# Attention front end: earlier rounding of queries and keys, GpSimd ordered after VectorE, new order at the edge to the channel MLP

**Profiler page.** How to read it: one execution, slowest core, us unless ns; L and a number is a source line. 1 busy time by engine, 2 the same in 40 slices (tenths; PEclk the granted TensorE clock), 3 DMA queues, 4 the chain that set the end, 5 groups by cost and what they waited for, 6 DMA issues and landing times.

```text
span 1029.9 us, 18136 instructions
## 1 busy us (share of the span) xinstructions
PE 1011.4 (98%) x7731; PEld 905.8 (88%) x7731; DVE 389.6 (38%) x690; ACT 290.9 (28%) x580; POOL 188.0 (18%) x159
## 2 busy tenths in 40 slices
PE   7999999999999999999999999999999999999998
PEld 5999899888989999999899999777899999999997
DVE  4697887882241321322313213555121212121211
ACT  4765565563331111111111112353111111111110
POOL 2552635567910000000000000044100000000000
PEclk8999999999999999999999999999999999999999
DMA  5322242433601010010010210675101010101000
GB/s 163 109 74 74 74 119 70 137 114 109 189 1 62 1 61 1 1 61 0 0 61 0 68 33 1 183 254 215 33 3 59 3 60 2 59 2 60 3 29 31
DMA packets 47649, 66.34 MB, mean 64 GB/s; under 512 B 22432, under 2 KB 23392, under 8 KB 47456
## 3 DMA queue, kind: packets, MB, share of 16 engines
q1 hardware_dynamic: 45856, 59.10, 18.4%
q10 hardware_dynamic: 1728, 6.29, 1.7%
HBM read 46.51 MB, written 18.87 MB: 63 GB/s over the span
## 4 chain that ended last, share of the span: by engine, by line
PE 91%; DVE 4%; POOL 3%; ACT 1%; issue 1%; DMA 0%; SPq 0%; DVEq 0%; ACTq 0%; POOLq 0%
PE mlp_hid L984 11%; PE mlp_hid L982 11%; PE mlp_y L997 11%; PE mlp_y L998 11%; PE mlp_hid L983 11%; PE mlp_y L996 11%; PE num L316 3%; PE kv L302 3%; PE proj L273 2%; PE proj L275 1%; PE proj L274 1%; PE mlp_turn_in L967 1%; PE four L322 1%; PE tok_y L1261 1%; PE pt L288 1%; PE four L325 1%
## 5 line engine op out<-in xcount | busy, mean ns | idle before, releaser
L1096 DVE SCALAR_TENSOR_TENSOR mlp_h_lo<-mlp_hid,mlp_h_hi 128x384 fp32r<-128x384 f32 x168 | 93.6, 557 | 466.5 <-ACT mlp_h_hi L1028 466.5
L982 PE MATMUL mlp_hid<-mlp_ut_hi,mlp_w_hi 128*128 128x384 f32 x672 | 229.7, 342 | 2.4 <-POOL mlp_w_lo L944 2.4
L984 PE MATMUL mlp_hid<-mlp_ut_hi,mlp_w_lo 128*128 128x384 f32 x672 | 227.1, 338 | 0.0
L983 PE MATMUL mlp_hid<-mlp_ut_lo,mlp_w_hi 128*128 128x384 f32 x672 | 226.0, 336 | 0.0
L1028 ACT ACTIVATE mlp_h_hi<-mlp_hid 128x384 fp32r<-128x384 f32 x168 | 82.6, 492 | 505.1 <-PE mlp_hid L984 505.1
L998 PE MATMUL mlp_y<-mlp_w_hi,mlp_h_lo 128*128 128x512 f32 x504 | 199.4, 396 | 0.0
L997 PE MATMUL mlp_y<-mlp_w_lo,mlp_h_hi 128*128 128x512 f32 x504 | 199.1, 395 | 0.0
L996 PE MATMUL mlp_y<-mlp_w_hi,mlp_h_hi 128*128 128x512 f32 x504 | 197.4, 392 | 0.3 <-DVE mlp_h_lo L1096 0.2
L944 POOL TENSOR_TENSOR mlp_w_lo<-mlp_w_raw,mlp_w_hi 128x1024 fp32r<-128x1024 f32 x26 | 61.7, 2394 | 409.8 <-DVE tok_x_lo L1316 396.5
L982 PEld LDWEIGHTS mlp_hid<-mlp_ut_hi,mlp_w_hi 128*128 128x128 f32 x672 | 126.6, 188 | 8.3 <-issue 2.6
L983 PEld LDWEIGHTS mlp_hid<-mlp_ut_lo,mlp_w_hi 128*128 128x128 f32 x672 | 126.6, 188 | 5.3
(11 more groups left out here) (123 smaller groups left out, 1162.4 us busy)
## 6 DMA issues: line engine op xcount, KB each, us to landing
mlp_u<-u_scratch SPq DMA_DIRECT2D x12, 768.0 KB, 4.6
mlp_w_raw<-in_w_mlp SPq DMA_DIRECT2D x14, 512.0 KB, 4.5
mlp_w_raw<-in_w_mlp ACTq DMA_DIRECT2D x12, 512.0 KB, 7.4
v<-in_v SPq DMA_DIRECT2D x16, 320.0 KB, 3.7
qk<-in_kT SPq DMA_DIRECT2D x16, 288.0 KB, 4.3
qk<-in_qT SPq DMA_DIRECT2D x16, 288.0 KB, 4.2
u_scratch<-x_all SPq DMA_DIRECT2D x4, 1152.0 KB, 6.4
x_scratch<-mlp_u SPq DMA_DIRECT2D x5, 768.0 KB, 3.5
```

The lines of the kernel that those rows point to most:

```text
L982: nc.tensor.matmul(out, w_hi[:, j, col], hi, start=(c == 0), stop=False)
L983: nc.tensor.matmul(out, w_hi[:, j, col], lo, start=False, stop=False)
L984: last = nc.tensor.matmul(out, w_lo[:, nf - 1 - j, col], hi, start=False, stop=(c == DC - 1))
L1096: nc.vector.scalar_tensor_tensor(out=h_lo[:, j % 2, :], in0=hid[j % 2][:, 0:BT], scalar=0.0, in1=h_hi[:, j % 2, :], op0=ALU.max, op1=ALU.s ...
```

**Timings so far.**

| what | value |
|---|---|
| time, median of three runs | 1030.07 us |
| profiled execution, its own time | 1031.78 us |
| its span | 1029.9 us |
| granted TensorE clock, mean over the span | 0.993 |
| TensorE busy (matmul) | 1011.4 us, 98% |
| VectorE busy | 389.6 us, 38% |
| ScalarE busy | 290.9 us, 28% |
| GpSimd busy | 188.0 us, 18% |
| the chain that ended last | TensorE 91%, VectorE 4%, GpSimd 3%, ScalarE 1% |

**Task.**

```python
# q, k, v: [4, 8, 576, 64], w_phi: [64, 128], all float32
def phi(x):
    proj = x @ w_phi
    proj = proj - max(abs(proj), axis=-1)
    return concatenate([exp(proj), exp(-proj)])
kv = einsum('bhsf,bhsd->bhfd', phi(k), v); z = phi(k).sum(axis=2)
x = (phi(q) @ kv) / (phi(q) @ z + 1e-6)            # -> [4, 576, 512]

u = x + real(fft(fft(x, axis=1), axis=2))          # Fourier mixing
un = (u - mean) / sqrt(var + 1e-6)
x = u + relu(un @ w_ch1) @ w_ch2                   # 512 -> 2048 -> 512
u = x + token_mlp(x)                               # 576 -> 256 -> 576
out = u + relu(u @ w2_ch1) @ w2_ch2                # 512 -> 1536 -> 512
```

**Modification.**

- Loads: the queries and keys of a pair are loaded one iteration sooner than its values (`load` becomes `load_qk` and `load_v`).
- Rounding: ScalarE rounds keys and queries of the pair `k+3` together in the last slot of step `k`, where it rounded those of `k+2` in slots 2 and 4.
- Folds: GpSimd's fold of a pair waits for VectorE's sum and even fold of the same pair, where it waited for the pair's result. ScalarE's and VectorE's roundings of the two folds (`act_fold`, `dve_low`) move together.
- Adds: GpSimd's three adds per batch move from steps 3, 3 and 0 (of four) to steps 3, 0 and 1, ahead of the fold in the first two.
- The edge: VectorE's fold of pair 14 goes to the last slot of step 15; GpSimd waits for the normalised block ahead of weight chunks 0 and 1; chunk 2 is split ahead of the adds of batch 2, which all come after the attention; the last batch's pieces are given out as 0 to 2 behind the second matmul of chunk 0, 3 and 4 behind that of chunk 1, and 5 to 10 between the first matmuls of chunks 2 and 3.

```diff
@@ -214,11 +214,13 @@
         return four[(len(PIECES) * b + i) % 2]
 
 
-    def load(sp, p):
+    def load_qk(sp, p):
         if p.n >= 2:
             sp.wait_ge(qk_split, 2 * p.n - 2)
         sp.dma_start(qk[:, p.parity, KEY], dram["kT"][p.n]).then_inc(k_loaded[p.parity], 16)
         sp.dma_start(qk[:, p.parity, QUERY], dram["qT"][p.n]).then_inc(q_loaded[p.parity], 16)
+
+    def load_v(sp, p):
         if p.n >= 2:
             sp.wait_ge(kv_done, p.n - 1)
         else:
@@ -233,11 +235,16 @@
     def sync(sp):
         sp.dma_start(wphi[:, :], dram["wphi"]).then_inc(consts_loaded, 16)
         sp.dma_start(ident_a[:, :], dram["ident"]).then_inc(consts_loaded, 16)
-        load(sp, Pair(0))
-        load(sp, Pair(1))
+        load_qk(sp, Pair(0))
+        load_v(sp, Pair(0))
+        load_qk(sp, Pair(1))
+        load_v(sp, Pair(1))
         sp.dma_start(table[:, 0:TCOLS], dram["table"]).then_inc(table_loaded, 16)
+        load_qk(sp, Pair(2))
         for n in range(2, PAIRS):
-            load(sp, Pair(n))
+            if n + 1 < PAIRS:
+                load_qk(sp, Pair(n + 1))
+            load_v(sp, Pair(n))
             if n in (11, 15):
                 store(sp, n // 4 - 2)
         sp.wait_ge(qk_split, 2 * PAIRS)
@@ -425,7 +432,7 @@
 
     def tensor_beside(pe, what, j):
 
-        for i in {("second", 0): range(5), ("second", 1): range(5, len(PIECES))}.get((what, j), ()):
+        for i in {("second", 0): range(3), ("second", 1): range(3, 5), ("first", 2): range(5, len(PIECES))}.get((what, j), ()):
             pe_piece(pe, LAST, i)
 
 
@@ -512,13 +519,14 @@
                     act_kexp(act, Pair(following), REST)
             if s == 1 and k % 4 == 1 and 5 <= k:
                 act_fold(act, k // 4 - 1, 0)
+                act_fold(act, k // 4 - 1, 1)
             if s == 2:
                 if k >= 0:
                     act_qexp(act, p, 1)
                 if following < PAIRS:
                     act_kexp(act, Pair(following), KA)
-                if k + 2 < PAIRS:
-                    act_round(act, Pair(k + 2), KEY)
+                if k < 0:
+                    act_round(act, Pair(1), KEY)
             if s == 3:
                 if k >= 0:
                     act_kv(act, p)
@@ -526,10 +534,11 @@
                 if following < PAIRS:
                     act_kexp(act, Pair(following), KB)
             if s == 4:
-                if k + 2 < PAIRS:
-                    act_round(act, Pair(k + 2), QUERY)
-                if k % 4 == 1 and 5 <= k:
-                    act_fold(act, k // 4 - 1, 1)
+                if k < 0:
+                    act_round(act, Pair(1), QUERY)
+                if k + 3 < PAIRS:
+                    act_round(act, Pair(k + 3), KEY)
+                    act_round(act, Pair(k + 3), QUERY)
                 if k % 4 == 2 and 6 <= k:
                     act_row(act, k // 4 - 1)
                 if k == PAIRS - 2:
@@ -567,11 +576,13 @@
         if j == 1:
             for i in range(5):
                 act_piece(act, LAST, i)
-            act_row(act, LAST)
             act.wait_ge(fold_split, 2 * B)
             mlp1["act_weights"](act, [4])
         if j == 2:
-            for i in range(5, len(PIECES)):
+            for i in range(5, 9):
+                act_piece(act, LAST, i)
+            act_row(act, LAST)
+            for i in range(9, len(PIECES)):
                 act_piece(act, LAST, i)
             mlp1["act_weights"](act, [5])
         if j == 3:
@@ -626,6 +637,11 @@
         low, high = MIRROR[i]
         nc.vector.tensor_tensor(fold_s[:, :, low], fold_s[:, :, low], fold_s[:, :, high],
                                 ALU.add).then_inc(even_folded, 1)
+
+    def dve_fold(dve, p):
+        dve_sum(dve, p)
+        if p.n % 4 >= 2:
+            dve_even(dve, p.n // 4, p.n % 4 - 2)
 
     def dve_low(dve, b, k):
         wait_if(dve, s_done, 5 * b)
@@ -661,13 +677,13 @@
             if s == 2 and k >= 1:
                 if k % 4 == 1 and 5 <= k:
                     dve_low(dve, k // 4 - 1, 0)
+                    dve_low(dve, k // 4 - 1, 1)
                 dve_norm(dve, Pair(k - 1))
-                for n in [0, 1, 2] if k == 3 else [k - 1] if k > 3 else []:
-                    dve_sum(dve, Pair(n))
-                    if n % 4 >= 2:
-                        dve_even(dve, n // 4, n % 4 - 2)
-            if s == 4 and k % 4 == 1 and 5 <= k:
-                dve_low(dve, k // 4 - 1, 1)
+                for n in ready(k):
+                    if k < PAIRS - 1:
+                        dve_fold(dve, Pair(n))
+            if s == 4 and k == PAIRS - 1:
+                dve_fold(dve, Pair(k - 1))
             if s == 4 and k == PAIRS - 2:
                 mlp1["early_vector"][0](dve)
             if s == 0 and k == PAIRS - 1:
@@ -718,7 +734,9 @@
     def pool_fold(pool, p):
         b, i = p.n // 4, p.n % 4
         cols = slice(2 * DH * i, 2 * DH * i + 2 * DH)
-        pool.wait_ge(x_done, p.n + 1)
+        pool.wait_ge(summed, p.n + 1)
+        if i >= 2:
+            pool.wait_ge(even_folded, 2 * b + i - 1)
         if b > 0:
             pool.wait_ge(fold_split, 2 * b)
         else:
@@ -765,14 +783,15 @@
             nc.gpsimd.tensor_tensor(table_lo[:, THIRD[k]], table[:, THIRD[k]], table_hi[:, THIRD[k]],
                                     ALU.subtract).then_inc(table_split, 1)
         if k == PAIRS - 1:
+            pool.wait_ge(*mlp1["first_normed"])
             mlp1["gpsimd"](pool, (), 0, 2)
+        if k % 4 == 3 and 0 <= b < LAST - 1:
+            pool_add(pool, b, 0)
+        if k % 4 == 0 and b >= 1:
+            pool_add(pool, b - 1, 1)
         for n in ready(k):
             pool_fold(pool, Pair(n))
-        if k % 4 == 3 and b >= 0:
-            pool_add(pool, b, 0)
-            if k < PAIRS - 1:
-                pool_add(pool, b, 1)
-        if k % 4 == 0 and b >= 1:
+        if k % 4 == 1 and b >= 1:
             pool_add(pool, b - 1, 2)
             pool_row(pool, b - 1)
 
@@ -781,10 +800,13 @@
         for k in range(-1, PAIRS):
             pool_step(pool, k)
         pool_fold(pool, Pair(PAIRS - 1))
+        pool.wait_ge(fold_split, 2 * B)
+        mlp1["gpsimd"](pool, (), 2, 3)
+        pool_add(pool, LAST - 1, 0)
         pool_add(pool, LAST - 1, 1)
         pool_add(pool, LAST - 1, 2)
         pool_row(pool, LAST - 1)
-        mlp1["gpsimd"](pool, (), 2, 4)
+        mlp1["gpsimd"](pool, (), 3, 4)
         pool_add(pool, LAST, 0)
         pool.wait_ge(d_done, 2 * FRONT * B)
         mlp1["gpsimd"](pool, (), 4, 6)
@@ -1010,10 +1032,14 @@
             for what, n in extras(j):
                 if what == "in" and after:
                     pe_in(pe, after, n)
-            if j + 2 < nf:
-                pe_first(pe, k, j + 2)
-                if beside and not before:
-                    beside(pe, "first", j + 2)
+            ahead = [j + 2]
+            if beside and not before and j < 2:
+                ahead = [2, 3] if j else []
+            for n in ahead:
+                if n < nf:
+                    pe_first(pe, k, n)
+                    if beside and not before:
+                        beside(pe, "first", n)
 
 
     def act_in(act, k, c):
@@ -1180,7 +1206,7 @@
                 load_weights=load_weights, load_early=load_early, ident=ident, sync=sync, sync_last=sync_last,
                 gpsimd=gpsimd, tensor=tensor, scalar=scalar, vector=vector, early_vector=(early_stats, early_norm),
                 early_scalar=lambda act: act_root(act, Block(0, 0)), act_weights=act_weights, stored=stored,
-                y_done=(y_done, TILES * NBLOCK), banks_read=((tile_done, TILES * NBLOCK),),
+                y_done=(y_done, TILES * NBLOCK), first_normed=(normed, TILES), banks_read=((tile_done, TILES * NBLOCK),),
                 all_stored=(stored[1], all_stored),
                 wait_even=wait_even, first_in=first_in)
 
```

**Forecast.** The prediction took TensorE to bound the kernel, so that only stalls and clock could be won. Its terms, 4.8 + 1.6 + 1.9 - 0.5 = 7.8 us, gave 1022.3 us, between 1018 and 1027.5 us.

**Outcome.** New time over old: 0.9923, so faster.

| | before | after |
|---|---|---|
| median of the runs of this pair | 1029.53 us (4 runs) | 1021.85 us (4 runs, 1021.59 to 1022.16) |
| profiled execution, its own time | 1031.78 us | 1021.59 us |
| its span | 1029.9 us | 1019.8 us |
| VectorE busy | 389.6 us | 373.0 us |
| GpSimd busy | 188.0 us | 184.1 us |

The changed kernel takes 0.9923 of the time before, 95% interval 0.9906 to 0.994: about 7.9 us less. The two profiled executions lie 10.1 us apart in their spans, as the profiled one of before took 1031.78 us against a median of 1029.53 us. Executions of before differ by their granted clock: of 50 taken beside the experiments, the 10 with a mean clock of 0.997 took 1028.7 to 1029.2 us, the 24 with 0.995 took 1029.5 to 1031.1 us, and the 10 with 0.993, as in the profiled one, 1030.9 to 1032.1 us.

What follows compares the result with a forecast made beforehand.

Steps and rivals of the forecast that it cites:

- the two stalls in the attention: Steps 7 and 11: TensorE loses 2.4 us each beside full VectorE and GpSimd; VectorE gets 3.4 us back, gain 4.8 us.
- The low clock: Clock 0.96 for 41 us behind the first stall costs 1.6 us; 0.92 for 22 us at the edge, 1.8 us.
- The edge: Attention to MLP: removing the wait for weight chunk 2 and the low clock gains 4.2 us, 1.9 us after new waits.
- new waits of 0.4, 0.9 and 1 us: At the edge: 0.4 us ahead of piece 0, 0.9 us ahead of piece 2, chunk 7's split perhaps 1 us late.
- ScalarE's wait for the load of pair 2 at the start: First steps: rounding sooner may make ScalarE wait for this load, a cost of about 0.5 us.
- the clock terms: Gains from removing low clock: 1.6 us behind the first stall in the attention, 1.8 us at the edge.
- the terms for the edge and the start: Edge to the MLP: 1.9 us net gain; first steps: 0.5 us cost as ScalarE waits for a load.

**Why the prediction was right, and where its steps were off.**

The change makes the kernel 0.9923 as long, 1021.85 us against 1029.53 us, where 1022.3 us had been forecast. The main cause: VectorE's sums and folds, which read both their inputs from SBUF, no longer run beside GpSimd's adds and splits. At two places in the attention (the folds of pairs 7 and 11) a sum and a fold took 5.1 us beside them and take 1.1 us now; TensorE lost 2.4 us at each and loses nothing. In the two traces, which lie 10.1 us apart, the first place gives 4.1 us (with the low clock behind it), the second 2.7 us and the edge to the MLP 2.6 us, less 0.5 us in step 3 and 0.3 us behind step 13; the other 1.4 us lie in the first 25 us and go mostly with the clock there.

- That the two stalls in the attention would go was said, at 4.8 us for both, with VectorE held up by GpSimd as the reason. This was right; VectorE got 4.0 us back at each place, where 3.4 us had been counted. Replacing the adds by fills that only write kept GpSimd as busy (116 to 122.3 us) and let VectorE's two operations run at 0.56 us each. With the adds of these two steps shrunk to one column the kernel before took 0.9938 of its time. The Trainium skill, "SBUF — State Buffer", section "Who interferes with whom", states that a VectorE instruction with two SBUF inputs contends with a GpSimd instruction that reads SBUF, not with one that only writes it; these traces agree on both halves.
- Which part of the change does it was half wrong. The prediction gave the whole gain to the adds' new place and to the wait that puts GpSimd's fold behind VectorE's, and saw nothing in rounding sooner but a cost of 0.5 us at the start. Rounding sooner takes away GpSimd's wait for ScalarE ahead of its split (3.5 us in front of the adds), so that its reads are over before VectorE's fold: alone it removed both stalls. But alone it was worth 0.1% only, since in step 3 of the attention, where GpSimd started three folds beside VectorE's three sums, a stall of 4.6 us came up. The wait for VectorE's fold prevents that one; taken out of the changed kernel it cost 3.3 us. The adds' new place alone removed both stalls too and gained nothing, because the store behind them held up the load of the keys, ScalarE waited 5.9 us and TensorE 3.1 us. The earlier loads and rounding prevent that: taken out of the changed kernel they cost 3.6 us, and waits of 4.9 and 2.1 us of the same kind came back. Put back where they were in the changed kernel, the adds cost 2.0 us by the ratios, as VectorE's low parts of the folds then took 3.9 us for 1.8. Alone the four parts add up to +0.4 us, together they give -7.9 us.
- The low clock was put at 1.6 us behind the first stall and 1.8 us at the edge, from one execution of before. In that execution and the profiled one of after, both stretches came back (0.96 and 0.92 before, 1.00 after). But the execution read was 2.25 us above the median of before, and of 50 others only 11 had so low a mean clock (0.993 or less); 24 with 0.995 had a median 1.4 us shorter. For the median these 3.4 us were too much.
- The edge was put at 1.9 us net, after new waits of 0.4, 0.9 and 1 us. The waits measured were 0.5 us ahead of a Fourier piece and 0.5 us for weight chunk 7, and the edge gave 2.6 us in the trace and 1.5 us when done alone, by the ratio over eleven executions. The mechanism was right; the new waits, 1.0 us together, had been put at 2.3 us.
- ScalarE's wait for the load of pair 2 at the start, put at 0.5 us, was 0.26 us and delayed nothing that shows: at a clock of 1.00, the first `num` matmul began at 23.43 us with the earlier rounding and at 23.87 us without. Step 3, which the prediction left out, costs 0.5 us: the even fold there rose from 0.55 to 1.25 us beside GpSimd's first folds, which may start after VectorE's first sum.
- So a part of the hit is luck: the clock terms, too high for the median, and the terms for the edge and the start, too low, met near 7.8 us, and the cost of step 3 was left out. The total agrees better than its parts.

**What to carry to other kernels.**

When an engine's operation takes several times its usual duration, look at what the other engine reads at that moment, and take its duration alone from a place where the other one idles (0.55 us, not the 0.89 us that stood nearby). Freeing one engine to finish before the other can move the collision to another place (here a new stall of 4.6 us), so look where the two would now start together and hold one back there; the wait alone, without the freeing, left both stalls. Before moving work later, see which store waits for it and which loads stand behind that store in the same list. And price a low clock from many executions, not from the one that was profiled.

**What the runs showed of the hardware.**

- A VectorE operation of 0.55 us took 3.02 and 3.94 us beside GpSimd's reads, more than any one of GpSimd's operations there (1.7 us at most). The times look like waiting, not like slowing: in every case looked at it ended 0.4 us after the end of one of GpSimd's operations. In the kernel with the adds shrunk to one column a sum beside one split ended at 120.57 us, the split at 120.16 us; in the kernel before the sum ended at 121.58 us, the eight adds at 121.17 us, and the even fold at 124.64 us, the two splits at 124.22 us. So it can wait through several of GpSimd's operations, three adds or two splits; in the kernel before, GpSimd went on with its own fold at once (124.19 us) and VectorE's still got in, so not the whole run of back-to-back work has to end. What opens the way there is not shown.
- The multiply into `x_all`, which has one input in PSUM, took 0.95 us beside GpSimd's adds and alone.
- The clock fell behind some of TensorE's stalls and not behind others: before, 0.96 in the 41 us behind the first (all of it within 126 to 132 us, at 0.72) and 1.00 behind the equal second. In the kernel with the edge alone both were followed by a low clock (0.76 in 126 to 132 us, 0.79 in 180 to 186 us). At the edge the wait of 2.4 us for the weight chunk was followed by 0.72 in the 6 us behind it in the kernel before, and by 1.00 in the kernel with twelve fills for each add. What decides is open.
